# Attention folded onto one key square per unit, between the products of a mixture-of-experts kernel

## The edit

From block 4 on, but for the first block of a sequence pair (block 9), the two key squares of a unit become one. VectorE copies the score of the previous square over the own one above the diagonal (`copy_predicated`), and biases the single square. The exponentials, the normalisation, the transposes and the copy then handle 128 columns a head in place of 256. After the copy, VectorE makes a second, masked version of pT (keys below the diagonal), and once a block it subtracts the own values from those of the block before, so that the full square weighs V of the own block and the masked one weighs the difference; the 32 matmuls stay. From unit 13 on ScalarE adds the constant to the sums and normalises, and VectorE only inverts; in the head GpSimd adds the constant. On TensorE the weighing of values, with the waits that stood at the start of the slot, moves from before the scores to behind the first product.

```diff
+FOLD = 4
...
+def folded(n):
+
+    return n >= FOLD and n % SEQ != 0
+
+
+def width_of(n):
+
+    return P if folded(n) else keys_of(n)[0]
+
+
+def folded_before(n):
+
+    return sum(folded(m) for m in range(n))
...
+                def add_eps(i):
+
+                    pool.wait_ge(exp_done, i + 1)
+                    if i >= HP:
+                        pool.wait_ge(inverted, i - HP + 1)
+                    pool.tensor_scalar(total_eps[:, i % HP, :], total[:, i % HP, :], EPS, None, ALU.add
+                                       ).then_inc(eps_added, 1)
+
+                for i in range(3):
+                    add_eps(i)
...
+                for i in range(3, LEAD - 1):
+                    add_eps(i)
...
                 def exps(i):
-                    keys, hp = keys_of(i // HP)[0], i % HP
+                    keys, hp = width_of(i // HP), i % HP
                     act.wait_ge(biased, i + 1)
...
+                    if folded(i // HP):
+                        act.activation(pT[:, i % HP, 0:2 * P], t_of(i)[:, 0:2 * P], ACT.Copy).then_inc(t_copied, 1)
+                        return
...
+                def add_eps(i):
+
+                    hp = i % HP
+                    act.wait_ge(exp_done, i + 1)
+                    act.wait_ge(inverted, i - HP + 1)
+                    act.activation(total_eps[:, hp, :], total[:, hp, :], ACT.Identity, bias=eps_tile[:, 0:1]
+                                   ).then_inc(sums_ready, 1)
+
+                def normalise(i):
+
+                    keys, hp = width_of(i // HP), i % HP
+                    act.wait_ge(inverted, i + 1)
+                    for s in range(2):
+                        done = act.activation(x_sc[:, i % XS, s, 0:keys], x_sc[:, i % XS, s, 0:keys], ACT.Copy,
+                                              scale=inv[:, hp, s:s + 1])
+                    done.then_inc(p_ready, 1)
+
                 def beat(i):
+                    if LEAD <= i - 1 < UNITS:
+                        normalise(i - 1)
                     if i < UNITS:
                         exps(i)
+                        add_eps(i)
...
+                    if folded(i // HP):
+                        own = i // HP % SEQ % 2 * P
+                        both = s_bank[:].rearrange("p (s c) -> p s c", s=2)
+                        above = before[:].bitcast(U16).rearrange("p (s c) -> p s c", s=1).broadcast_to([P, 2, P])
+                        dve.copy_predicated(both[:, :, own:own + P], above, both[:, :, P - own:2 * P - own]
+                                            ).then_inc(selected, 1)
+                        if i == FOLD * HP:
+                            dve.wait_ge(bias_folded, 1)
+                        dve.wait_ge(selected, folded_before(i // HP) * HP + hp + 1)
+                        for s in range(2):
+                            done = dve.tensor_tensor_reduce(
+                                out=x_sc[:, i % XS, s, 0:P], in0=both[:, s, own:own + P],
+                                in1=nbias[:, 2 * hp + s, 2 * P:3 * P], scale=-SCALE, scalar=3.0e38,
+                                op0=ALU.add, op1=ALU.min, accum_out=least[:, hp, s:s + 1])
+                        done.then_inc(biased, 1)
...
                 def normalise(i):
-                    keys, hp = keys_of(i // HP)[0], i % HP
-                    dve.wait_ge(exp_done, i + 1)
-                    dve.tensor_scalar(total_eps[:, hp, :], total[:, hp, :], EPS, None, ALU.add).then_inc(eps_added, 1)
+                    keys, hp = width_of(i // HP), i % HP
+                    if i == LEAD - 1:
+                        dve.wait_ge(exp_done, i + 1)
+                        dve.tensor_scalar(total_eps[:, hp, :], total[:, hp, :], EPS, None, ALU.add
+                                          ).then_inc(eps_added, 1)
                     dve.wait_ge(eps_added, i + 1)
...
+                def invert(i):
+
+                    dve.wait_ge(sums_ready, i - LEAD + 1)
+                    dve.reciprocal(inv[:, i % HP, :], total_eps[:, i % HP, :]).then_inc(inverted, 1)
...
+                def keep_below(i):
+
+                    hp = i % HP
+                    dve.wait_ge(t_copied, i + 1)
+                    both = pT[:, hp, :].rearrange("p (m s c) -> p m s c", m=2, s=2)
+                    dve.tensor_tensor(both[:, 1], both[:, 0],
+                                      low_half[:].rearrange("p (s c) -> p s c", s=1).broadcast_to([P, 2, P]), ALU.mult
+                                      ).then_inc(masked, 1)
+
+                def values_less(n):
+
+                    dve.wait_ge(v_in[n % VS], (n // VS + 1) * 16)
+                    dve.wait_ge(pv_done, n)
+                    dve.tensor_tensor(v_sb[:, (n - 1) % VS, :], v_sb[:, (n - 1) % VS, :], v_sb[:, n % VS, :],
+                                      ALU.subtract).then_inc(v_less, 1)
+
+                def unfold(i):
+                    if i - TURN - 1 < UNITS and folded((i - TURN - 1) // HP):
+                        keep_below(i - TURN - 1)
+                    if i % HP == 0 and folded(i // HP - 1):
+                        values_less(i // HP - 1)
+
                 def after_scores(i):
-                    if 0 <= i - 1 < UNITS:
+                    if i - 1 == LEAD - 1:
                         normalise(i - 1)
                     if i >= 1 and (i - 1) // HP + 1 < NB:
                         rest_of_qk((i - 1) // HP + 1, (i - 1) % HP)
...
+                    if i < UNITS:
+                        invert(i)
...
                             add_bias(i)
+                        if i is not None:
+                            unfold(i)
...
+                        if t == 0 and c == 1:
+                            dve.tensor_tensor(nbias[:, :, 2 * P:3 * P], nbias[:, :, P:2 * P], nbias[:, :, 0:P],
+                                              ALU.max).then_inc(bias_folded, 1)
...
                     for s in range(2):
-                        for j in range(keys_of(i // HP)[0] // P):
-                            at_ = (2 * s + j) * P
+                        for j in range(width_of(i // HP) // P):
+                            at_ = s * P if folded(i // HP) else (2 * s + j) * P
                             done = pe.transpose(t_of(i)[:, at_:at_ + P], x_sc[:, i % XS, s, j * P:(j + 1) * P],
                                                 ident[:])
...
+                    if folded(n):
+                        pe.wait_ge(masked, folded_before(n) * HP + HP)
+                        pe.wait_ge(v_less, folded_before(n) + 1)
+                        for hp in range(HP):
+                            for j, b in enumerate((n, n - 1)):
+                                for s in range(2):
+                                    done = pe.matmul(o_bank[s * D:(s + 1) * D, hp * P:(hp + 1) * P],
+                                                     v_sb[:, b % VS, hp * P + s * D:hp * P + (s + 1) * D],
+                                                     pT[:, hp, (2 * j + s) * P:(2 * j + s + 1) * P],
+                                                     start=(j == 0), stop=(j == 1))
+                        done.then_inc(pv_done, 1)
+                        return
                     for hp in range(HP):
                         for j, b in enumerate(blocks):
                             for s in range(2):
...
                                                  start=(j == 0), stop=(j == len(blocks) - 1))
                     done.then_inc(pv_done, 1)
 
-                def before_mlp(i):
-                    if i >= WEIGH and (i - WEIGH) % HP == 0 and i > LEAD + 1:
+                def weigh_in_slot(i):
+                    if (i - WEIGH) % HP == 0 and i > LEAD + 1:
                         weigh_values((i - WEIGH) // HP)
...
                 def mlp_slot(t, c, i):
                     if i is not None:
-                        if t >= 1 and c == 4:
-                            pe.wait_ge(x2T_ready, t * BLK1)
-                        if t >= 1 and c == 9:
-                            pe.wait_ge(mask_ready, t)
-                        if t >= 1 and c == 14:
-                            pe.wait_ge(placed, t)
-                        before_mlp(i)
+                        if i < UNITS:
+                            scores(i)
...
                                       h_bank[c % 2]).then_inc(h_ready, 1)
                     if i is not None:
+                        if t >= 1 and c == 4:
+                            pe.wait_ge(x2T_ready, t * BLK1)
+                        if t >= 1 and c == 9:
+                            pe.wait_ge(mask_ready, t)
+                        if t >= 1 and c == 14:
+                            pe.wait_ge(placed, t)
+                        weigh_in_slot(i)
                         after_mlp(i)
...
+        "low_half": np.tril(np.ones((P, P), np.float32), -1),
```

More of the change, by code:

```diff
@@ L8 @@
 F32, F32R, BF16 = mybir.dt.float32, mybir.dt.float32r, mybir.dt.bfloat16
-I32, U32 = mybir.dt.int32, mybir.dt.uint32
+I32, U32, U16 = mybir.dt.int32, mybir.dt.uint32, mybir.dt.uint16
```

(26 more changed lines are left out.)

## The program it belongs to

```python
def _attn_ref(q, k, v):                       # (4, 8, 576, 64) each
    rel = pos[:, None] - pos[None, :]
    bias = slopes[:, None, None] * (-np.abs(rel))[None]
    mask = (rel >= 0) & (rel < 128)
    scores = np.where(mask, q @ k.T / sqrt(64) + bias, -1e9)
    attn = np.exp(scores - scores.max(-1))
    return (attn / (attn.sum(-1) + 1e-9)) @ v

def _moe_ref(x, w_in, w_out, s, b):           # x: (2304, 512), w_in: (512, 2048)
    r = np.maximum(x @ w_in, 0.0)
    return (s * (r * r) + b) @ w_out

def _moe2_ref(x, ...):                        # 8 experts, the top 2 of noisy logits
    ...
```

## Baseline

| what | value |
|---|---|
| time, median of 3 runs | 1051.67 us (1049.68 to 1051.96) |
| the profiled execution's own time | 1053.08 us |
| its span in the trace | 1051.0 us, granted clock 0.996 |
| TensorE / VectorE / ScalarE / GpSimd busy, of the span | 98% / 62% / 45% / 11% |
| chain that ended last, by engine | PE 92%, DVE 2%, ACT 2% |
| 25 to 75 us (head): PE / DVE / ACT busy | 44.36 / 41.62 / 36.14 us of 50 |
| 75 to 130 us | 54.87 / 42.52 / 34.62 us of 55 |
| 130 to 200 us | 69.40 / 52.92 / 42.89 us of 70 |
| 270 to 340 us | 69.70 / 51.65 / 42.63 us of 70 |
| VectorE's normalisation of 128x256, mean | 355 ns, of which two a unit; its sum + eps 174 ns |
| VectorE's bias pass of 128x256 / of 128x128, mean | 420 / 286 ns, two a unit |
| ScalarE's copy of pT, 128x512 / 128x256, mean | 581 / 370 ns |

### One profiled run, no edit

How to read it: one execution, slowest core, us unless ns; L and a number is a source line. 1 busy time by engine, 2 the same in 40 slices (tenths; PEclk the granted TensorE clock), 3 DMA queues, 4 the chain that set the end, 5 groups by cost and what they waited for, 6 DMA issues and landing times.

```text
span 1051.0 us, 18037 instructions
## 1 busy us (share of the span) xinstructions
PE 1031.8 (98%) x5803; PEld 895.1 (85%) x5804; DVE 648.7 (62%) x1935; ACT 477.6 (45%) x986; POOL 118.2 (11%) x122
## 2 busy tenths in 40 slices
PE   8899999999999999999999999999999999999997
PEld 4788888888898889889888888988879889889896
DVE  6887777767876777755757755545545436545422
ACT  7776565556665556545554233323323323233211
POOL 0000000200200020020012011111121111211211
PEclk9999999999999999999999999999999999999999
DMA  7567734744643342132365535442523415423312
GB/s 213 165 195 223 237 112 150 241 141 141 199 146 118 98 160 84 41 121 81 113 219 181 161 90 170 140 131 77 181 88 121 167 63 189 133 70 132 114 50 101
DMA packets 77064, 146.02 MB, mean 139 GB/s; under 512 B 11964, under 2 KB 14780, under 8 KB 76864
## 3 DMA queue, kind: packets, MB, share of 16 engines
q1 hardware_dynamic: 68032, 124.90, 37.9%
q0 software_dynamic: 8960, 20.21, 5.4%
HBM read 124.08 MB, written 46.78 MB: 163 GB/s over the span
## 4 chain that ended last, share of the span: by engine, by line
PE 92%; DVE 2%; ACT 2%; issue 2%; SPq 1%; DMA 1%; DVEq 0%; POOL 0%; POOLq 0%; ACTq 0%
PE bank L1344 24%; PE bank L1346 24%; PE bank L1345 23%; PE bank L1508 8%; PE bank L1325 3%; PE bank L1312 2%; PE bank L1291 1%; PE bank L1516 1%; PE bank L1292 1%; PE bank L1439 1%; PE bank L1446 1%; ACT x_sc L642 1%; PE bank L1363 1%; SPq L403 0%; DMA qk_raw<-in_qk 0%
## 5 line engine op out<-in xcount | busy, mean ns | idle before, releaser
L1344 PE MATMUL bank<-w_hi,g_hi 128*128 128x512 f32 x312 | 127.5, 409 | 1.1 <-DVE g_lo L1221 0.9
L1346 PE MATMUL bank<-w_hi,g_lo 128*128 128x512 f32 x312 | 122.6, 393 | 0.0
L1345 PE MATMUL bank<-w_lo,g_hi 128*128 128x512 f32 x312 | 122.0, 391 | 0.0
L697 ACT ACTIVATE relu<-bank 128x384 f32<-128x384 f32 x96 | 47.3, 492 | 151.0 <-PE bank L1346 150.9
L930 DVE SCALAR_TENSOR_TENSOR relu<-relu,sb_scale 128x384 f32<-128x384 f32 x96 | 59.2, 617 | 66.2 <-ACT relu L697 66.1
L563 POOL DMA_INDIRECT rows_scratch<-x,slot x36 | 39.3, 1091 | 503.6 <-DVE x L1011 494.4
L797 ACT ACTIVATE g_hi<-bank 128x384 fp32r<-128x384 f32 x56 | 27.5, 492 | 141.5 <-PE bank L1346 141.5
L1188 DVE SCALAR_TENSOR_TENSOR g_lo<-bank,g_hi 128x384 fp32r<-128x384 f32 x56 | 31.1, 556 | 72.6 <-ACT g_hi L797 72.4
L642 ACT ACTIVATE x_sc<-x_sc,least 128x256 f32<-128x256 f32 (+1 forms) x144 | 69.8, 488 | 7.6 <-DVE least L877 7.1
L807 ACT ACTIVATE relu<-bank 128x512 f32<-128x512 f32 x34 | 20.4, 599 | 115.8 <-PE bank L1508 115.8
L924 DVE TENSOR_TENSOR w_now_lo<-stage_a,w_now_hi 128x1024 fp32r<-128x1024 f32 x48 | 58.7, 1224 | 19.5 <-ACT w_now_hi L691 19.2
(11 more groups left out here) (217 smaller groups left out, 2739.5 us busy)
## 6 DMA issues: line engine op xcount, KB each, us to landing
stage_a<-in_w_first SPq DMA_DIRECT2D x92, 256.0 KB, 3.0
stage_a<-in_w_second SPq DMA_DIRECT2D x92, 256.0 KB, 3.4
qk_raw<-in_qk SPq DMA_DIRECT2D x120, 128.0 KB, 2.7
y_scratch<-in_blank SPq DMA_DIRECT2D x13, 768.0 KB, 6.0
stage_b<-in_w_first SPq DMA_DIRECT2D x28, 256.0 KB, 3.0
stage_b<-in_w_second SPq DMA_DIRECT2D x28, 256.0 KB, 3.8
rows_scratch<-in_blank SPq DMA_DIRECT2D x8, 774.0 KB, 6.4
rows<-rows_scratch SPq DMA_DIRECT2D x8, 774.0 KB, 6.9
```

What stands on the lines that cost most here:

```text
L697: act.activation(relu[:, (t * C1 + c) % GR, :], h_bank[c % 2][:, 0:TOK1], ACT.Relu).then_inc(relu_ready, 1)
L1344: pe.matmul(psum, lh, rh, start=(first and n == 0), stop=False)
L1345: pe.matmul(psum, lh, rl, start=False, stop=False)
L1346: done = pe.matmul(psum, ll, rh, start=False, stop=(last and n == len(pairs) - 1))
```

## On the chip

The kernel needs nearly the same time, 0.2% more.

The changed kernel takes 1053.4 us (median of 20 runs, 1050.19 to 1056.76); the kernel before takes 1051.34 us in as many (1049.68 to 1052.19). The ratio is 1.002, with a 95% interval of 1.0011 to 1.0029: 2 us slower, where 13 us faster was forecast.

What follows compares the result with a forecast made beforehand. TensorE was taken to set the time, busy 69 to 70 of every 70 us from 130 us on. The terms -11 - 3 + 2 - 1 = -13 us gave 1038.5 us, range 1031 to 1048.

Steps and rivals of the forecast that it cites:

- The transposes, -11 us: On TensorE, folding drops two of four transposes in 13 blocks of four units: 52 x 0.22 = 11 us saved.
- gained almost whole: While attention runs between the first expert layer's products, nearly all work leaving TensorE's queue was to shorten the time.
- The moved weighing, -3 us: Value weighing behind the first product: 3 us back over about 13 places, if VectorE masks within that product's 2 us.
- The 2 us for new stalls: VectorE waits within a slot for the exponentials, delaying its next selection and mask, mainly where weights are split: 2 us.
- The slot chain: Relu through mask outlasts a slot of about 5 us; TensorE stalls 0.4 us in 52 beats: 1058 us; slower 0.11.
- ScalarE's 30 us of new work: ScalarE's added passes and addition, less savings: under 0.6 us a unit, about 30 us in all, mostly into idle time.
- The head, -1 us: In the head, VectorE loses an addition of 0.17 us per unit, giving perhaps 1 us.

## Review

### Why the prediction was wrong

The forecast was 1038.5 us, from four terms: -11 for the transposes, -3 for the moved weighing, +2 for new stalls, -1 in the head. The kernel took 1053.4.

**The main cause.** TensorE waits at the weighing of values for VectorE's mask of the transposed scores. The mask needs nothing but a copy that is long done, but in VectorE's program order it stands behind the split of the slot's weights, the selection and the bias passes. The waits ahead of five weighings sum to 7.0 us in the profiled execution, the longest two of 2.08 and 2.60 in the first tile; after each of these the granted clock fell, to 0.67 and 0.57 over 4 us, which by estimate cost 3.4 us more. With the mask alone put at the end of the beat before, on the same engine and with the same waits, the kernel took 1043.26 us: 10.1 us less than the changed kernel, and 8 less than the kernel before. The Trainium skill, "TensorE: Matmul & The Clock Gate", section "Architectural detail: the array is 16× 32×32, not 1× 128×128", says that VectorE and ScalarE are strict FIFO; the trace agrees: the mask began at 120.11 us, 3.5 after the end of the copy that it reads.

**The transposes, -11 us: the price was right, "gained almost whole" was not.** From product to product over the transposes it was 0.85 us before and 0.63 after, so 0.22 for two, 52 times. What the folding is worth with its mask early depends on who normalises. With ScalarE normalising it is 10.4 us (1053.7 without folding, 1043.26 with), partly because the folding relieves ScalarE. With VectorE normalising, and GpSimd still adding the constant in the head, it is 5.1 us (1048.76 and 1043.67). And the kernel before with only the weighing moved took 1047.92 us, so that the kernel with the early mask is 4.7 us faster than that, where the transposes gave back 11.4 of queue. Of the rest, 3.0 us are new waits of TensorE from 60 to 490 us (4.0 in place of 1.0: for ScalarE's copy of the transposes and of the tile's output, and for split weights); what the remaining 3.7 are is not known. This is most of the 4.8 us by which the kernel with the early mask stays above the forecast.

**The moved weighing, -3 us: right in itself, but the condition attached to it failed.** Done alone in the kernel before, it took the time from 1051.21 to 1047.92 us. The 3 us do not follow from the row that was read: 0.39 us in 13 places would be 5.1. That place was one of the longer ones, and over all 15 places the distance fell by 3.2 us, so the size came out right with some luck. The prediction added "if the new masking is done within the 2 us of the first product" and then counted the gain as if it were. The chain could have been added up, mostly from rows of before: in the first tile, where every slot splits weights, ScalarE's high part began 2.9 us after the relu (77.89 to 80.77), and with half a microsecond of new work 3.4 (3.6 in the trace after, 113.36 to 117.00); then 1.05 for the high part, 1.2 for VectorE's low part, and, with the sizes of the trace after, 0.45 for the selection, 0.4 for the bias passes and 0.4 for the mask. That is about 6.9 us after the relu, against a next weighing some 4.8 us after it (113.36 to 118.1 in the trace after): a wait of 2 us, near the 2.08 and 2.60 measured.

**The 2 us for new stalls: the step that failed, in size and in mechanism.** The prediction expected a later mask, mainly in slots that split weights, but laid it to VectorE's wait for the sums of the exponentials. That wait was small: 2.7 us in six places, on VectorE. The stall came from the new dependency of TensorE on VectorE's mask, and from its place in VectorE's order, behind the split of weights, which itself waits for ScalarE; with the clock it cost 10.1 us. The slot chain was named as the way to a slower kernel, but as 0.4 us in each of 52 beats; in fact it touched only places where TensorE needs the result within the slot.

**ScalarE's 30 us of new work, "mostly into idle time": only half right.** The size was right: ScalarE is busy 508.2 us in place of 477.6. With two squares a unit, ScalarE's normalisation and addition cost 4.9 us (1048.76 to 1053.7), as TensorE waits up to 1.23 us for the copy of the transposes at the start of each tile after the first. With the squares folded and the mask early, moving the normalisation back to VectorE changed nothing (1043.67 against 1043.26); with the mask late it was worse, 1056.26, as VectorE then reached the mask later in the later tiles. So ScalarE's load was not what held the changed kernel.

**The head, -1 us: not confirmed.** The constant on GpSimd, on top of the moved weighing, gave 1048.76 against 1047.92 us, with overlapping intervals. In the changed kernel VectorE waits 5.8 us in all for GpSimd's sums, 3.5 at one place, and in the profiles the first relu of the first layer begins at 40.41 us, where it began at 40.34.

**The spread, in part open.** The changed kernel's 20 executions spread over 6.6 us, those of before over 2.5. The spread goes with the clock: the eight above 1054.2 us had a mean granted clock of 0.990 to 0.994, the five below 1051.7 one of 0.995 to 0.997. The Trainium skill, "TensorE: Matmul & The Clock Gate", section "What's actually happening", has a gate that gives 1.2 GHz to an idle array and 2.4 to a busy one. The trace after agrees in so far as the clock fell behind the two longest waits. But with the normalisation back on VectorE, waits of 1.72 and 2.41 us in the same places left the granted clock from 60 to 131 us at 1.00, where the changed kernel had 0.95. What decides this stays open, and so does where the clock fell in the executions that were not profiled. A low mean need not come from these waits: the kernel with the early mask had means of 0.994 to 0.996 in its four executions, all within 0.6 us of each other, and in the profiled one the clock was low in the first 40 us (0.87).

### What to carry to other kernels

A transformation that saves work on the bounding engine often pays with a small new operation on a side engine. Cost that operation not by its duration (0.42 us here) but by its place in the side engine's order: add up the chain from the last thing that engine waits for, and compare it with the moment at which the bounding engine asks. If the operation's input is ready a slot earlier, issue it there; here one moved block of two lines was worth 10 us. And do not count what leaves the bounding engine's queue as gained: price the change with the side work where it will be, as here the same folding was worth 10.4 us with one engine normalising and 5.1 with the other.

### What the runs showed of the hardware

- In the changed kernel's profiled execution, waits of 2.08 and 2.60 us of TensorE were each followed by a fall of the granted clock to the half level: 512-column products then began 0.43 us apart (124.95 to 125.38), and 0.23 once it was back. By estimate the falls cost 3.4 us on top of the 4.7 of the waits. Waits of 1.72 and 2.41 us in the same places, with the normalisation back on VectorE, were not followed by one.
- An addition of 128x2 elements took, in the mean, 0.17 us on VectorE (the kernel before), 0.24 on GpSimd and 0.30 on ScalarE (the changed kernel); on ScalarE the next operation began 0.20 us after its start.
- The predicated copy of 128x256 elements inside PSUM, the matmuls' result memory, took 0.42 us on VectorE, as long as a bias pass over as many elements.
- In the profiles, the part behind the last relu of the first layer, whose code is the same in both kernels, took 507.8 us before and 505.7 after (543.21 to 1051.0 and 546.83 to 1052.5). Why is not known; by this the spans differ by 1.5 us only, where the parts up to that relu differ by 3.6.
